# Experts of a routed block in an order fixed by seven chunks' counts, with two tiles run during the last routing

### What does this kernel compute?

```python
x = attention(q, k, v)                  # blockwise causal, reshaped to 2304 tokens x 512
h = x @ w_in;  x = (h - np.tanh(h)) @ w_out            # dense block, 512 -> 2048 -> 512
out = x.copy()
do_compute = x @ w_skip > 0
xc = x[do_compute]
logits = xc @ w_gate                                    # 8 experts
e_idx = np.argmax(logits, axis=1);  gate_w = softmax(logits)[e_idx]
for e in range(8):
    mask = e_idx == e
    if not mask.any(): continue
    y[mask] = gate_w[mask] * (np.maximum(xc[mask] @ w1[e], 0) @ w2[e])   # 512 -> 1024 -> 512
out[do_compute] = xc + y
```

### Which lines change?

A count of the first seven chunks' tokens is taken on PE in the last chunk (at `f` = 8). From it DVE makes an order of the experts (`order_experts`, `order_tiles`): the one with most tokens first, then the others by number, those with no token so far last. SP loads the weights in this order, and begins with half 0 only when it is there (`order_ready`). POOL gathers two tiles of the first expert from the rows of the first seven chunks (`rec_early`, `xg_early`), and PE, ACT and DVE run these two tiles between the instructions of the last routing. The tables (`bases`, `tables`) now go by places p in the order, an expert with no tile gets none, and the tiles that are done are taken off. `tab_free` is kept for the second half of a place; the first half waits for the first products alone (`tab_through` on `he_done`). On a tile index k counts the early tiles too, j only the others, k = j + 2.

```diff
             sp.wait_ge(xc_lo, KC * NCH)
-            load_half(0, 0)
-            load_half(0, 1)
+            sp.wait_ge(order_ready, 1)
+            first = number(sp, order[0:1, 0:1], NE - 1)
+            load_half(0, 0, first)
+            load_half(0, 1, first)
             store_rows(NCH - 1)
             sp.wait_ge(xg_in, 16)
...
+            pool.wait_ge(rows_stored, 16 * NR * (NCH - 1))
+            pool.wait_ge(order_ready, 1)
+            for i in range(EARLY):
+                at = number(pool, early_base[0:1, i:i + 1], SPARE)
+                pool.dma_start(rec_early[:, i, :], lists_t[bass.ds(at, 1)].rearrange("o p c -> (o p) c")).then_inc(early_in, 16)
+            pool.wait_ge(early_in, 16 * EARLY)
+            for i in range(EARLY):
+                pool.indirect_dma_start(
+                    out=xg_early[:, i, :], out_offset=None, in_=out[0:TOK - CH],
...
             pool.wait_ge(rows_stored, 16 * NR * NCH)
-            pool.wait_ge(tab_ready, 1)
+            pool.wait_ge(base_ready, 1)
...
                 wait_apart(act, w_ready, h + 1)
                 if free is not None:
-                    wait_apart(act, y_done, number(act, free, NTAB))
+
+                    wait_apart(act, he_done, number(act, free(tab_through), 2 * NTAB))
+                    wait_apart(act, y_done, number(act, free(tab_free), NTAB))
...
+            out_xe(0)
+            act.wait_ge(w_ready, 2)
+            high_pieces(1, range(0, 4))
+            act.wait_ge(shifted, NCH)
+            act.activation(r_exp[:], r_d[:], ACT.Exp).then_inc(gate_exp, 1)
+            rows(NCH - 1, 0)
+            high_pieces(1, range(4, PIECES))
+            out_he(0, (0,))
+            rows(NCH - 1, 1)
+            out_he(0, (1,))
+            out_xe(1)
+            rows(NCH - 1, 2)
...
+                    if f == 9 and last:
+                        order_experts()
+                    if f == 11 and last:
+                        order_tiles()
...
+            def order_experts():
...
+                dve.wait_ge(counted_early, 1)
+                step(dve.tensor_copy(o_cnt[:], route_ps[0:1, 96:96 + NE]))
+                step(dve.tensor_reduce(o_max[:], o_cnt[:], AX_X, ALU.max))
...
+                step(dve.tensor_scalar(early_base[:], o_base[:], float(SPARE), None, ALU.add))
+                dve.sem_inc(order_ready, 1)
...
-            then(dve.tensor_scalar(c_nt[:], c_nt[:], 1.0, None, ALU.max))
...
+                then(dve.tensor_scalar(tab_free[:, 2:NE, 1], c_end[:, 0:NE - 2], 1.0 + EARLY, None, ALU.add))
+                then(dve.tensor_scalar(tab_through[:, 2:NE, 0], c_end[:, 0:NE - 2], 2.0, 2.0 * EARLY, ALU.mult, ALU.add))
...
             dve.sem_inc(y_ready, 1)
+            low_half(0)
+            low_xe(0)
+            low_half(1, range(0, 1))
+            choose(NCH - 1)
+            low_half(1, range(1, 2))
+            dve.wait_ge(counted, 1)
+            place_tokens(NCH - 1)
+            then = stepper(R_STEPS * NCH)
+            bases(then)
+            low_xe(1)
+            low_ht(0)
+            low_half(1, range(2, PIECES))
+            tables(then)
+            finish_early(0)
+            low_ht(1)
+            low_xe(2)
...
+            turn_early(0)
+            logits(NCH - 1)
+            turn_rows(NCH - 1, 0)
+            first_product(0, 0, (0,))
+            rank(NCH - 1)
+            count(r_sofar[:, NR, :], counted)
+            turn_rows(NCH - 1, 1)
+            first_product(0, 0, (1,))
+            turn_early(1)
+            turn_rows(NCH - 1, 2)
+            turn_he(0)
+            first_product(1, 0)
+            second_product(0, 0)
+            turn_he(1)
+            turn_gathered(0)
             pe.wait_ge(tab_ready, 1)
             last_tile = number(pe, last_of[0:1, 0:1], MAXT + NE - 2)
+            first_product(2, place(0))
+            turn_gathered(1)
+            second_product(1, 0)
             with pe.Fori(0, last_tile) as j:
```

More of the change, by code:

```diff
@@ L58, in routed_transformer_block @@
     NTAB = MAXT + NE + 3
+    EARLY, O_HALF = 2, 11
     SLOTS = NE * TOK
@@ L630, in high_half @@
                 if free is not None:
-                    wait_apart(act, y_done, number(act, free, NTAB))
[L632 to L635, removed]
+                    wait_apart(act, he_done, number(act, free(tab_through), 2 * NTAB))
+                    wait_apart(act, y_done, number(act, free(tab_free), NTAB))
+                high_pieces(h, range(PIECES))
             split_x(0)
@@ L1152, in rank, with count @@
                           skip_group_check=True).then_inc(ranked, 1)
+            def count(sofar, done):
+                pe.matmul(route_ps[0:RT, 96:96 + NE], ones[:], sofar, start=True, stop=True, skip_group_check=True).then_inc(done, 1)
             def chunk(c, first, last):
@@ L1165, in chunk @@
                             rank(c - 1)
+                        if f == 8 and last:
+                            pe.wait_ge(rec_ready, c)
+                            count(r_sofar[:, 0, :], counted_early)
                 output(c, FT - 2, first)
@@ L1171, in _, with turn_xe, turn_early, turn_gathered @@
             each_chunk(pe, chunk)
-            logits(NCH - 1)
-            turn_rows(NCH - 1, 0)
-            rank(NCH - 1)
-            pe.matmul(route_ps[0:RT, 96:96 + NE], ones[:], r_sofar[:, NR, :], start=True, stop=True,
-                      skip_group_check=True).then_inc(counted, 1)
-            for t in range(1, NR):
-                turn_rows(NCH - 1, t)
-            def turn_xe(j):
-                pe.wait_ge(xg_in, 16 * j + 16)
-                if not (isinstance(j, int) and j == 0):
-                    pe.wait_ge(xe_low, j)
-                for kk in range(KC):
-                    last = pe.transpose(xe_ps[:, P * kk:P * kk + P], xg[:, P * kk:P * kk + P], ident[:])
-                last.then_inc(xe_turned, 1)
+            def turn_xe(k, rows):
+                if not (isinstance(k, int) and k == 0):
+                    pe.wait_ge(xe_low, k)
+                for kk in range(KC):
+                    last = pe.transpose(xe_ps[:, P * kk:P * kk + P], rows[:, P * kk:P * kk + P], ident[:])
+                last.then_inc(xe_turned, 1)
+            def turn_early(i):
+                pe.wait_ge(early_xg, 16 * EARLY)
+                turn_xe(i, xg_early[:, i, :])
+            def turn_gathered(j):
+                pe.wait_ge(xg_in, 16 * j + 16)
+                turn_xe(j + EARLY, xg)
             def weights(h, part, at):
                 return we[:, bass.ds(h % 4, 1), part, at:at + 512].rearrange("p o n -> p (o n)")
-            def first_product(j):
-                h = 2 * number(pe, tab_e[0:1, bass.ds(j, 1)], NE - 1)
+            def place(j):
+                return number(pe, tab_p[0:1, bass.ds(j, 1)], NE - 1)
+            def first_product(k, p, parts=(0, 1)):
+                h = 2 * p
                 pe.wait_ge(w_split, h + 1)
-                pe.wait_ge(xe_low, j + 1)
-                for n in range(2):
+                pe.wait_ge(xe_low, k + 1)
+                for n in parts:
                     for kk in range(KC):
```

293 lines of the change are left out of this document (180 added, 113 removed).

### What did one profiled run look like?

How to read it: one execution, slowest core, us unless ns; L and a number is a source line. 1 busy time by engine, 2 the same in 40 slices (tenths; PEclk the granted TensorE clock), 3 DMA queues, 4 the chain that set the end, 5 groups by cost and what they waited for, 6 DMA issues and landing times.

```text
span 897.6 us, 18924 instructions
## 1 busy us (share of the span) xinstructions
PE 840.5 (94%) x6038; PEld 720.1 (80%) x6039; DVE 479.8 (53%) x1224; ACT 328.9 (37%) x852; POOL 258.4 (29%) x329
## 2 busy tenths in 40 slices
PE   6999999979999999999999999999749779999993
PEld 3555555549999999999999999999637658888882
DVE  4788888866544443444444445444623565556161
ACT  3777777741121211212112121221414555545250
POOL 4777777768301000010100101001122313233331
PEclk9999999999999999999999999999759989999998
DMA  8244444314100000000000000006033655665100
GB/s 174 60 103 103 101 102 104 77 49 111 44 1 28 0 26 0 9 18 0 26 0 18 9 0 26 1 20 196 28 119 106 210 190 201 215 215 193 61 23 8
DMA packets 83194, 66.77 MB, mean 74 GB/s; under 512 B 63163, under 2 KB 63163, under 8 KB 83153
## 3 DMA queue, kind: packets, MB, share of 16 engines
q1 hardware_dynamic: 77824, 60.56, 23.8%
q0 software_dynamic: 4144, 5.38, 1.8%
q10 hardware_dynamic: 1184, 0.30, 0.2%
HBM read 60.86 MB, written 9.08 MB: 78 GB/s over the span
## 4 chain that ended last, share of the span: by engine, by line
PE 91%; DVE 2%; DMA 1%; issue 1%; ACT 1%; POOL 1%; ACTq 0%; POOLq 0%; DVEq 0%; SPq 0%
PE psum L1099 66%; PE psum L1007 6%; PE psum L1029 6%; PE psum L978 5%; PE psum L963 2%; PE psum L1135 2%; PE psum L1209 1%; PE psum L1143 1%; PE psum L1186 1%; ACT we L552 1%; DVE neg_max L729 1%; DMA q_rows<-in_q_dram 1%; DVE x_lo L777 0%; DMA lists<-rec,slot_i 0%; POOL probs L455 0%
## 5 line engine op out<-in xcount | busy, mean ns | idle before, releaser
L644 ACT ACTIVATE tanh_h<-psum 128x288 f32<-128x288 f32 x128 | 52.5, 410 | 312.9 <-PE psum L1099 312.9
L1099 PE MATMUL psum<-x_hi,wi_hi 128*128 128x288 f32 x512 | 155.0, 303 | 2.8 <-ACT x_hi L552 1.6
L1099 PE MATMUL psum<-x_lo,wi_hi 128*128 128x288 f32 x512 | 152.2, 297 | 0.0
L1099 PE MATMUL psum<-x_hi,wi_lo 128*128 128x288 f32 x512 | 151.9, 297 | 0.0
L1099 PE MATMUL psum<-g_hi,wo_hi 128*128 128x288 f32 x512 | 150.8, 295 | 0.0
L1099 PE MATMUL psum<-g_hi,wo_lo 128*128 128x288 f32 x512 | 150.8, 294 | 0.0
L1099 PE MATMUL psum<-g_lo,wo_hi 128*128 128x288 f32 x512 | 150.7, 294 | 0.0
L845 DVE TENSOR_TENSOR g<-psum,tanh_h 128x288 f32<-128x288 f32 x128 | 58.4, 456 | 145.5 <-ACT tanh_h L644 143.8
L479 POOL DMA_INDIRECT lists<-rec,slot_i x24 | 23.3, 972 | 366.6 <-DVE slot_i L834 316.3
L455 POOL TENSOR_SCALAR probs<-probs,row_inv 128x384 f32<-128x384 f32 (+2 forms) x96 | 97.8, 1028 | 59.4 <-DVE row_inv L736 59.4
L1099 PEld LDWEIGHTS psum<-x_hi,wi_hi 128*128 128x128 f32 x512 | 97.1, 190 | 3.6 <-issue 3.5
(11 more groups left out here) (136 smaller groups left out, 1338.1 us busy)
## 6 DMA issues: line engine op xcount, KB each, us to landing
w_half<-in_moe_w_dram SPq DMA_DIRECT2D x64, 512.0 KB
q_rows<-in_q_dram SPq DMA_DIRECT2D x32, 144.0 KB, 3.0
out_dram<-x_rows SPq DMA_DIRECT2D x24, 192.0 KB, 2.1
k_rows<-in_k_dram SPq DMA_DIRECT2D x30, 144.0 KB, 3.2
v_rows<-in_v_dram SPq DMA_DIRECT2D x32, 128.0 KB, 2.3
w_raw<-in_moe_w_in_dram SPq DMA_DIRECT2D x16, 256.0 KB, 3.5
w_raw<-in_moe_w_out_dram SPq DMA_DIRECT2D x16, 256.0 KB, 2.5
v_rows<-in_v_dram SPq DMA_DIRECT2D x32, 16.0 KB, 2.2
```

Source lines behind the costliest of these rows:

```text
L644: act.activation(tanh_h[:, f % 2, :], h_ps[:, f % 2, 0:CH], ACT.Tanh).then_inc(tanh_done, 1)
L1099: mm = pe.matmul(dst, w, m, start=(first and n == 0), stop=(last and n == 2), skip_group_check=True)
```

### How fast was the old version?

| | |
|---|---|
| median of 3 executions | 899.46 us (898.41 to 899.86) |
| the profiled execution | 899.37 us, of which span 897.6 us |
| PE busy / DVE / ACT / POOL | 840.5 / 479.8 / 328.9 / 258.4 us |
| mean granted TensorE clock | 0.967 |
| end of the last chunk's matmuls | 637.3 us |
| end of the last expert matmul | 885.5 us |

### What was predicted before the run?

Bounds: the last routing's chain of almost no products, then nearly all matmuls tile by tile, with two stalls. Anchor -1.3, steps -24.9 and stalls -12.1 sum to -38.3: 899.4 to 861.1, range 853 to 870.

### What happened to the run time?

The edit saved 4.1% of the run time.

The changed kernel takes 863.55 us (median of 4 executions, 859.56 to 864.28) where the one before takes 899.66 in the same comparison: a ratio of 0.959, 95% interval 0.956 to 0.962, so 4.1% faster. The forecast was 861 in 853 to 870. The profiled execution took 863.56 us, span 861.9, mean granted clock 0.983 for 0.967. The two slices that stood at 7 and 5 tenths in the earlier trace rows stand at 8 and 8.

The account below looks back on a forecast made before the run.

Parts of the forecast that it names:

- 1, fewer tiles: Tile loop behind the anchor: 15 tiles, two done at the anchor, 12 steps remain where there were 14; -24.9 us.
- 2, the stalls: Loop: wait for a whole expert's last second product gone, 15.6 us of stalls become 3.5 (bounds 1 and 6); -12.1.
- the 20 that I had named as a sign of being wrong: Loop after the anchor: a step of 20 us left between second products would show the prediction wrong.
- 3, the order: DVE in the last chunk: order there at 625.7, its 29 small instructions costing PE nothing; 6 us if that cover failed.
- 4, half 0: First weight load waits for the order: half 0 ready at 636.9, x_t copies end at 642.6; +3.9 on the routing.
- 5, the routing: Last routing with an early tile's twelve matmuls inside: slots at 654.8, 8.4 later; gathered tile at 670.2.
- 6, the anchor: End of the second early tile's second product, after the last routing: 685.7, 1.3 before the old anchor.
- the early tiles are given back: Rival, last routing: low clock, half 0 at 640 or late row stores; 870 to 876, chance 0.13.
- POOL did not become the bound: Rival, tile loop: POOL's gathers beside longer weight loads set the turn; 902 at 15.6 a turn, chance 0.04.
- The order did what it says: Rival, expert order: expert 6's lead or the empty place lost, empty tile and a stall stay; 875, chance 0.02.

Follow-up runs that it names:

- the run by number: Changed kernel without the rule that the largest expert comes first, experts with tokens by number and the empty one last; 870.10 us, 0.969 of the kernel before.
- the second profile: Profile of the changed kernel run again unaltered as the yardstick; 863.08 us, 0.960 of the kernel before.
- the light loads: Changed kernel with half the bytes of each weight load left out from half 2 on; 859.58 us, 0.957 of the kernel before.
- six chunks and spread: Changed kernel with the order taken from six chunks' counts and tab_halves smoothed to spread conversions over more turns; 847.00 us, 0.944 of the kernel before.

### Why was the prediction right?

The forecast was -38.3 us; the profiled execution shows -35.8. The stalls gave 3.2 less than forecast and the anchor 1.0 less; turns and tail, at which the forecast had no gain beyond the two tiles, gave 1.0 and 0.7 more, which is luck. By its steps:

*1, fewer tiles.* Right. 15 tiles, 12 turns behind the anchor; 24.5 us for the two early tiles by experiment. Turns became 12.37 for 12.45, 1.0 us in all, which I had not foreseen.

*2, the stalls.* Here the amount was roughly right and the reason given was not. I wrote of the old wait that it was the stall and that it was gone. Put back in the changed kernel it costs 3.4 us, of which 1.0 to 1.6 in the step; taken out of the kernel before it wins 1.6. Behind it stood loads of 10 us each, four halves due in two turns, and two conversions in one turn. What shortened the stalls from 15.6 to 6.7 is mostly that the largest expert stands first: the run by number has the new wait and no empty tile either, and its stalls are 14.0. The stall that stays was described as two conversions ahead of one `out_he`, and that is part of it; its size was 6.7 for 3.5, above the 6 that was my upper bound, and in the second profile the step of 19.7 came close to the 20 that I had named as a sign of being wrong. The waiting alone is 3.5; the term missed is the clock, which I had as a bound only (3.2, in transposes and product). One reading of mine was wrong inside the part that fits: half 6 landed 8.9 us into its turn, in the 5 to 9 that I gave, but I had it due by 9.6. The loads of numbers stand behind its landing, so by the rows it was due near 6.6, and was late; the light loads show 2.5 to 3.5 us for it.

*3, the order.* `early_base` was written at 624.67 for 625.7, and PE lost nothing by it: its last dense matmul ended at 636.8 for 637.3.

*4, half 0.* It came at 636.1 for 636.9, the copies ended at 641.6 for 642.6: late by 2.9, not 3.9. The load took about 9.9. The trace does not agree with the estimate of 6.8 worked out from the Trainium skill, DMA: Bandwidth & Descriptors, section on the anatomy of one DMA, which is for DMAs of POOL's kind; these are SP's.

*5, the routing.* Here two errors met. I had the early rows landed before PE needs them; they landed at 642.0 and were what the chain waits for, 0.4 behind the copies, with 1.1 of transposes that my sum did not have between copies and logits. This ate up what the earlier copies had won. In the second profile it is the other way round: the rows are there at 641.6, and the copies end last, at 643.9. The twelve matmuls took 4.9 for 5.3 and the slots were there at 654.3 for 654.8. But from there to the gathered tile it was 18.3 for 15.4, since the lists' writes took 6.20 for 3.48: 672.5 for 670.2.

*6, the anchor.* 686.7 for 685.7, with the product behind the gathered tile at full clock; in the second profile it took 1.6 more and the anchor was 689.3. What the sum did not show is how much was to be had. It had logits and twelve matmuls at half clock, but it charged half 0 with 3.9 for the delay alone; with half 0 early the copies are 3.7 earlier, the early rows' 1.5 go, and 4.0 of clock come back.

Of the rivals, the one in which the early tiles are given back is out by the run with them empty, and POOL did not become the bound: in the loop of the changed kernel PE waits for ACT and DVE in the one long step and for no gather. The order did what it says.

### What carries over to other kernels?

An order that depends on data should be fixed as early as the data allow: the same order from six chunks' counts in place of seven was worth 0.9%, since transfers start on it. That fewer counts give the same order holds for these inputs. Where a stall ends on one wait, ask what would end next before you credit the wait: here wait and load hid each other, and only removing both showed it. Work that is due in bursts (two conversions in one turn, none in another) can be spread by its table alone; here this was worth 6.1 us.

### What did the runs show of the hardware that was not expected?

Small transfers beside large ones were slow, by an amount that varies. The two loads of 128 records of 8 bytes took 5.78 us from the second's issue while 2 MB of weights were moving; the same kind of load takes 1.96 to 2.05 with nothing beside it (`rec_ahead`, kernel before and changed). In the six-chunk run, where the weights' traffic stops some 1.3 us after the second's issue, POOL waited 2.65 for the same records. The two gathers of early rows took 3.6 and 6.2 in the changed kernel and 4.0 and 4.7 in the six-chunk run, both times beside weights; a gather alone takes 3.41.

The clock after one and the same break is not the same. With half 0 early (expert written into the program, six chunks, six chunks and spread) PE has the same break in all three kernels: the first early tile's transposes, then 0.97 us of idling for the copies, then the logits. In the first and the last the clock stays at 1.00. In the six-chunk run it was down for a part of the next stretch:

```profile
640.00:644.00 4.00, 4.00 (x13) 3.19 (x12) 2.61 (x14) 2.78 (x6) 0.00 (x0) 0.58 0.17 49
```

The lists' writes took 5.1 to 6.2 us in the nine profiles of changed kernels whose chain goes through them, 3.2 to 3.7 in the four of the kernel before and its variants. The stores of the chunk's rows ran beside them for longer (issued until 658.4 in the changed kernel, with the lists' last write at 657.9; until 648.9 before, with it at 649.7); whether that is the cause was not tried.
